# Side work of a routed two-layer kernel moved to three places of a tile, weight splits spread over three tiles, one-hot rows in 16 bit

## The chip, the cores and the metric

The kernel runs on one core of a Trainium2 chip. The metric is the device time of one execution in microseconds (us), lower is better. "PE" is TensorE (matrix multiply), "DVE" is VectorE, "ACT" is ScalarE, "POOL" is GpSimd and "SP" is SyncE, which here only issues transfers.

## What is computed

A short convolution per token, then two mixture-of-experts layers, the first with two experts for a token, the second with one (from the reference, shortened):

```python
# x: (2, 3584, 192), weight_gen: (2, 3584, 8 heads, 7 taps)
w = softmax(weight_gen, axis=-1)
x = einsum('bshk,bskhg->bshg', w, seven_last_tokens(x)).reshape(7168, 192)

# layer 1: w_gate, w_noise (192, 8), noise (7168, 8), w1 (8, 192, 1024), w2 (8, 1024, 192)
noisy = x @ w_gate + log1p(exp(x @ w_noise)) * noise
top2 = two largest of noisy for each token; share = softmax of the two
out[token] += share * (relu(x[token] @ w1[e]) @ w2[e])     # for both experts e

# layer 2: its own w_gate, w1, w2
e = argmax(x @ w_gate); gate = softmax(x @ w_gate)[e]
out[token] = gate * (relu(x[token] @ w1[e]) @ w2[e])
```

## The kernel before

The 7168 tokens are two chunks of 3584. With two layers that makes four **passes**, p = 0 to 3 (layer 1 of chunk 0 and 1, layer 2 of chunk 0 and 1). A pass is a run of **tiles** of 256 rows gathered by expert: 32, 32, 18 and 19 tiles with these inputs, 101 in all, about four tiles for an expert in passes 0 and 1, one to four in passes 2 and 3. Tile j of a pass does this:

- PE forms `ps_h` = rows times w1 in fp32 split in a high and a low part (40 matmuls in four pairs of column groups; after the third pair it runs `side()`), then `ps_y` from `h_hi` and `h_lo` (32 matmuls). After the third of the eight steps of `ps_y` it turns the rows of tile j+1 into `ps_x` (L1372, L1373), once ACT has added to `ps_x_free`.
- ACT copies the four groups of `ps_h` to `h_hi` (L1162), later the turned rows to `xa_hi`, `xb_hh` (L1124, L1125), and `y_lo` (L1184).
- DVE makes `h_lo` of each group (L877), then `xa_lo`, `xb_lo` of the next tile's rows (L866, L867), and adds up `y` (L890). PE's `ps_y` waits for `h_lo`, its next `ps_h` for `xa_lo` and `xb_lo`, its next `ps_y` for `y`.
- POOL gathers the rows of tile j+2 and scatters `y`. SP loads the weights of the expert after next into `w1a_raw`, `w1b_raw`, `w2_raw`, each as soon as DVE has read the raw buffer.

The weights of the next expert are split in the first tile of each expert: the high parts on ACT, the low parts in `split_weights` on DVE (L846, L848, L850).

While a pass runs, DVE, ACT and PE prepare the next one by **side work** tied to the tile number. In pass 0, tiles 0 to 13, DVE convolves two token columns of chunk 1 a tile (`convolve_products` L784 ahead of `h_lo`, `convolve_sums` L794 to L800 ahead of `y`). In passes 1 and 2 seven tiles each combine the results of layer 1, four columns a tile. ACT stages these columns (`stage_columns`, L1097), PE turns them and multiplies them with the gate weights (`turn_columns` L1304, `score_columns`), ACT reads the turned columns back (`read_turned`, L1104) out of `ps_x`. After that come the choice of experts, their counts, `place`, and the marking: for each token a one-hot row over 128 row numbers and 74 tile numbers (`mark`, L727 to L732), which PE multiplies (`find_rows`, `find_some`) into the list of rows. In the front of the kernel, ahead of tile 0, all this is done for pass 0 with nothing beside it.

The order on each engine is written out by hand: `side_a` stands ahead of the `h_lo` of a tile, `side_b` ahead of the `y` of a tile, and the numbers that say in which tile a step stands are

```python
        COUNT = (SCORE[0] + 4, SCORE[1] + 1, SCORE[2] + 1)
        MARK = (COUNT[0] + 2, COUNT[1] + 3, COUNT[2] + 3)
        MARKS = 7
```

Of the kernel before, what the change touches and what calls it, by code (L numbers as in the profile page):

```python
# [5 lines left out]
F32 = mybir.dt.float32  # L6
# [14 lines left out]
def build(nc, x, weight_gen, w_gate1, w_noise, noise, w1_1, w2_1, w_gate2, w1_2, w2_2, out):  # L21
# [28 lines left out]
    with ctx:  # L50
# [16 lines left out]
        iota_f = sb("iota_f", [P, P])  # L67
        iota_h = sb("iota_h", [P, P], F16)
        token_val = sb("token_val", [P, 2 * TP])
# [29 lines left out]
        narrow = [sb(f"narrow{i}", [P, TP]) for i in range(4)]  # L99
# [10 lines left out]
        row_of = sb("row_of", [P, 2, TP])  # L110

        RING = 14
        HOT = P + NA
        hot_ring = taps[0][:, :, :].rearrange("p a k -> p (a k)").bitcast(F16)[:, 0:RING * HOT].rearrange("p (n w) -> p n w", w=HOT)
        hot_all = x_pad[:, :].bitcast(F16)[:, 0:2 * TP * HOT].rearrange("p (n w) -> p n w", w=HOT)
# [29 lines left out]
        y = sb("y", [P, SUB, D])  # L145

# [64 lines left out]
        y_loaded = [sem(f"y_loaded{c}") for c in range(C)]  # L211
        y_loaded_late = [sem(f"y_loaded_late{c}") for c in range(C)]
# [31 lines left out]
        assert 2 * MARKS == RING  # L244
        MARK_STEPS = tuple(TP * choices_of // (2 * MARKS) for choices_of in (2, 1, 1))
# [5 lines left out]
        def hots_before(p):  # L251

            return sum(TP * choices(q) for q in range(p))

# [49 lines left out]
        best1, best2, index, _ = narrow  # L304
# [27 lines left out]
        def _(sp):  # L332
# [36 lines left out]
            def load_y(p):  # L369

                c = p - 1
                sp.wait_ge(y_scattered, (first_tile(sp, p) + 1) * SUBS16)
                sp.wait_ge(found_ready, p + 1)
                for g in range(TP // AHEAD):
                    at = slice(g * AHEAD, (g + 1) * AHEAD)
                    for k in range(2):
                        src = y_rows[k * N + c * S:k * N + (c + 1) * S, :].rearrange("(q t) d -> q t d", q=P)
                        sp.dma_start(results[k][:, at, :], src[:, at, :]).then_inc((y_loaded if g < EARLY else y_loaded_late)[c], 16)

            def side(p, j):  # L380
# [7 lines left out]
                elif p <= C:  # L388
                    with sp.If(j == MARK[p]):
                        for half in range(2):  # L390
                            sp.wait_ge(scaled, 2 * (q - C) + half + 1)
# [58 lines left out]
        def _(pool):  # L450
# [6 lines left out]
            pool.iota(iota_f[:, :], pattern=[[1, P]], base=0, channel_multiplier=0,  # L457
# [85 lines left out]
        def _(dve):  # L543
# [328 lines left out]
            def tile(p, g0, n, j, before_splits, before_results, ahead=True):  # L872
# [12 lines left out]
                if ahead:  # L885
                    split_ahead(p, j)
# [586 lines left out]
```

## Time and profile before

| | |
|---|---|
| time, median of 3 runs | 1273.76 us (1272.84 to 1273.8) |
| the profiled execution | 1273.75 us; span from first to last instruction 1272.0 us |
| PE busy | 1107.1 us, 87% of the span, mean granted clock 0.942 |
| DVE busy | 816.0 us, 64% |
| ACT busy | 530.6 us, 42% |
| POOL busy | 482.1 us, 38% |
| of the chain that ended last | PE 64%, DVE 17%, issue 7%, ACT 5%, DMA 3% |

The granted clock is the share of TensorE's full rate (2.4 GHz) that it was given; it has two levels here, 1.0 and 0.5. A stretch with a mean of 0.93 was at half rate for 14% of its time. Idle time of an engine says little as long as another one sets the pace, so the rows below are taken stage by stage.

### The profile page before, as it was taken

Reading aid. Unit: us, or ns where it says so; the run is one execution under the profiler, and the core shown is the slowest. Engines: PE = TensorE matmul, PEld = TensorE weight load, DVE = VectorE, ACT = ScalarE, POOL = GpSimd, SP = SyncE. Lnnn points to the kernel's source line nnn. Section 1 sums busy time; section 2 is a strip of 40 time slices with the busy share of each in tenths; the row PEclk is TensorE's granted clock in tenths of the full one; section 3 lists DMA queues with packets and bytes.
Section 4 is the critical chain, followed back from the end, with each engine's and each line's share of the span. In section 5 each row is a group of like instructions: output and inputs, shape, how many; then the busy total and the mean of one; then the engine's idle time right before and its main releaser. Section 6 shows DMA issues by size and latency. Waiting matters only on the chain.

```text
span 1272.0 us, 28017 instructions
## 1 busy us (share of the span) xinstructions
PE 1107.1 (87%) x8218; PEld 1067.8 (84%) x8219; DVE 816.0 (64%) x1372; ACT 530.6 (42%) x1037; POOL 482.1 (38%) x621
## 2 busy tenths in 40 slices
PE   3951598988988999999998999997999878999996
PEld 1641588887988999999988999997999878999996
DVE  9979687887467865553567655445654874655552
ACT  2240233434434434464542444435655532554442
POOL 1000253544433535443335444443333443444442
PEclk9975798998998999998998999999999979999998
DMA  7242212133533133631325332238442463443420
GB/s 234 59 146 62 80 47 81 36 95 89 157 95 90 42 104 104 247 115 43 97 76 167 98 106 81 69 103 265 122 115 73 114 203 93 121 138 102 118 83 21
DMA packets 97780, 136.47 MB, mean 107 GB/s; under 512 B 25994, under 2 KB 75981, under 8 KB 97484
## 3 DMA queue, kind: packets, MB, share of 16 engines
q1 hardware_dynamic: 78284, 92.96, 25.4%
q0 software_dynamic: 19456, 43.04, 11.3%
q8 instruction: 18, 0.29, 0.1%
q14 instruction: 22, 0.18, 0.0%
HBM read 104.74 MB, written 34.54 MB: 109 GB/s over the span
## 4 chain that ended last, share of the span: by engine, by line
PE 64%; DVE 17%; issue 7%; ACT 5%; DMA 3%; DVEq 1%; ACTq 1%; POOL 1%; SPq 1%; POOLq 0%; PEldq 0%
PE ps_y L1416 19%; PE ps_y L1417 8%; PE ps_h L1386 6%; PE ps_h L1396 6%; PE ps_h L1390 6%; PE ps_h L1387 6%; PE ps_h L1393 6%; DVE prod L584 3%; PE ps_x L1372 2%; PE ps_x L1373 2%; DVE w_hl L850 2%; DVE prod L596 1%; DMA row<-x_rows,read_now 1%; DMA w1a_raw<-in_moe_w_dram 1%; PE ps_route L1322 1%
## 5 line engine op out<-in xcount | busy, mean ns | idle before, releaser
L1416 PE MATMUL ps_y<-w_hl,h_hi 128*128 128x384 f32 x1480 | 465.3, 377 | 35.0 <-DVE h_lo L877 35.0
L1417 PE MATMUL ps_y<-w_hl,h_lo 128*128 128x192 f32 x1480 | 379.5, 256 | 0.0
L877 DVE SCALAR_TENSOR_TENSOR h_lo<-ps_h,h_hi 128x512 fp32r<-128x512 f32 x404 | 258.0, 684 | 185.3 <-ACT h_hi L1162 184.5
L1162 ACT ACTIVATE h_hi<-ps_h 128x512 fp32r<-128x512 f32 x404 | 219.5, 595 | 322.2 <-PE ps_h L1396 321.9
L1416 PEld LDWEIGHTS ps_y<-w_hl,h_hi 128*128 128x128 f32 x1480 | 290.2, 196 | 40.1 <-DVE h_lo L877 39.5
L1417 PEld LDWEIGHTS ps_y<-w_hl,h_lo 128*128 128x128 f32 x1480 | 294.6, 199 | 0.0
L480 POOL DMA_INDIRECT row<-x_rows,read_now x202 | 205.0, 1015 | 121.0 <-POOL read_now L476 83.5
L1386 PE MATMUL ps_h<-xa_hi,w1a_hi 128*128 128x256 f32 (+1 forms) x808 | 235.7, 292 | 8.2 <-issue 4.0
L1390 PE MATMUL ps_h<-xa_lo,w1a_hi 128*128 128x256 f32 (+1 forms) x808 | 229.8, 284 | 0.2 <-DVE xa_lo L866 0.2
L1387 PE MATMUL ps_h<-xa_hi,w1a_lo 128*128 128x256 f32 (+1 forms) x808 | 229.7, 284 | 0.0
L1393 PE MATMUL ps_h<-xb_hh,w1b_hl 128*128 128x256 f32 (+1 forms) x808 | 229.4, 284 | 0.0
L1396 PE MATMUL ps_h<-xb_lo,w1b_hl 128*128 128x256 f32 (+1 forms) x808 | 229.4, 284 | 0.0
L498 POOL DMA_INDIRECT y_rows<-y,write_now x128 | 140.4, 1097 | 77.2 <-POOL write_now L493 57.7
L1386 PEld LDWEIGHTS ps_h<-xa_hi,w1a_hi 128*128 128x128 f32 x808 | 156.6, 194 | 12.0 <-issue 9.8
L1387 PEld LDWEIGHTS ps_h<-xa_hi,w1a_lo 128*128 128x128 f32 x808 | 157.3, 195 | 0.0
L1390 PEld LDWEIGHTS ps_h<-xa_lo,w1a_hi 128*128 128x128 f32 x808 | 156.9, 194 | 0.4 <-DVE xa_lo L866 0.4
L1393 PEld LDWEIGHTS ps_h<-xb_hh,w1b_hl 128*128 128x128 f32 x808 | 157.0, 194 | 0.0
L1396 PEld LDWEIGHTS ps_h<-xb_lo,w1b_hl 128*128 128x128 f32 x808 | 156.9, 194 | 0.0
L476 POOL COPY read_now<-read_from 128x2 int32 (+1 forms) x101 | 19.0, 188 | 338.8 <-PE ps_x L1373 211.6
L866 DVE TENSOR_TENSOR xa_lo<-ps_x,xa_hi 128x256 fp32r<-128x256 f32 x101 | 42.9, 425 | 132.9 <-ACT xb_hh L1125 132.5
L890 DVE TENSOR_TENSOR y<-ps_y,y_lo 128x384 f32<-128x384 f32 x101 | 56.0, 555 | 95.3 <-ACT y_lo L1184 73.5
L1184 ACT ACTIVATE y_lo<-ps_y 128x384 f32<-128x384 f32 x101 | 49.7, 492 | 160.3 <-PE ps_y L1417 160.2
(182 smaller groups left out, 1329.1 us busy)
## 6 DMA issues: line engine op xcount, KB each, us to landing
w_raw<-in_moe_w_dram SPq DMA_DIRECT2D x32, 768.0 KB, 6.7
w1a_raw<-in_moe_w_dram SPq DMA_DIRECT2D x32, 512.0 KB, 3.6
w1b_raw<-in_moe_w_dram SPq DMA_DIRECT2D x64, 256.0 KB
x_pad<-in_x_dram SPq DMA_DIRECT2D x2, 2688.0 KB, 10.5
x_pad<-y_rows SPq DMA_DIRECT2D x14, 384.0 KB, 3.9
prod<-y_rows SPq DMA_DIRECT2D x14, 384.0 KB, 4.6
x_rows<-tok SPq DMA_DIRECT2D x4, 1344.0 KB, 6.3
row<-x_rows,read_now POOLq DMA_INDIRECT x202
```

Source lines behind the costliest of these rows:

```text
L480: pool.indirect_dma_start(out=row[:, u, :], out_offset=None, in_=x_rows[p], in_offset=bass.IndirectOffsetOnAxis(ap=read_now[:, u:u + 1], a ...
L498: pool.indirect_dma_start(out=dst, out_offset=bass.IndirectOffsetOnAxis(ap=write_now[:, u:u + 1], axis=0), in_=y[:, u, :], in_offset=None, ...
L877: nc.vector.scalar_tensor_tensor(out=h_lo[:, i * GF:(i + 1) * GF, :], in0=ps_h[:, i, :].rearrange("p (f t) -> p f t", f=GF), scalar=0.0, i ...
L890: nc.vector.tensor_tensor(y[:, :, :], ps_y[:, :, 0:D], y_lo[:, :, :], ALU.add).then_inc(y_ready, 1)
L1162: act.activation(h_hi[:, i * GF:(i + 1) * GF, :], ps_h[:, i, :].rearrange("p (f t) -> p f t", f=GF), ACT.Relu).then_inc(h_hi_ready, 1)
L1386: nc.tensor.matmul(dst[f % 2], w1a_hi[b][:, cols], xa_hi[:, 0:rows], start=True, stop=False)
L1387: nc.tensor.matmul(dst[f % 2], w1a_lo[b][:, cols], xa_hi[:, 0:rows], start=False, stop=False)
L1390: nc.tensor.matmul(dst[f % 2], w1a_hi[b][:, cols], xa_lo[:, 0:rows], start=False, stop=False)
L1393: nc.tensor.matmul(dst[f % 2], w1b_hl[b][:, cols], xb_hh[:, 0:rows], start=False, stop=False)
L1396: last = nc.tensor.matmul(dst[f % 2], w1b_hl[b][:, cols], xb_lo[:, 0:rows], start=False, stop=True)
L1416: nc.tensor.matmul(ps_y[:, u, 0:2 * D], h_hi[:, i, cols], w2_hl[b][:, f, :], start=(i == 0), stop=False)
L1417: last = nc.tensor.matmul(ps_y[:, u, 0:D], h_lo[:, i, cols], w2_hl[b][:, f, 0:D], start=False, stop=(i == FC - 1))
```

## The change

The work on DVE gets three places in a tile where it had two: ahead of `h_lo` (`before_splits`), between `h_lo` and the row splits (`after_splits`), and ahead of `y` (`before_results`). The low parts of an expert's three weights are made in three tiles in place of one. ACT reads the turned columns after its second `h_hi` group in place of its fourth. The one-hot rows are made from 16-bit inputs, four columns interleaved, 8 columns a batch in the front and 16 + 12 in one tile later, so that the marking of a pass takes half the tiles. The first expert's weights are split in the convolution of the front, and the loads of layer 1's results are signalled in three parts.

```diff
-        COUNT = (SCORE[0] + 4, SCORE[1] + 1, SCORE[2] + 1)
+        COUNT = (SCORE[0] + 3, SCORE[1] + 1, SCORE[2] + 1)
...
-        MARKS = 7
-        EARLY = 2
+        BATCH = 8
+        FIRST_MARKS = 16
+        EARLY = ((0, 2), (2, 4), (4, TP // AHEAD))
+        MARK_STEPS = (2, 1, 1)
...
+                nc.vector.tensor_tensor(hot[:, :, P:HOT, :], rows_4[:, 0:NA, :].unsqueeze(1).broadcast_to(tiles),
+                                        columns(tile_marks, tiles), ALU.is_equal).then_inc(marked, 1)
...
+            def split_w1_ahead(p, j):
+
+                with dve.If(dve.snap(split_1a_at) == j):
...
+                    split_w1a(s, b)
...
+                    dve.reg_alu(split_2_at, split_1b_at, j + 2, ALU.min)
+                    dve.reg_alu(split_1b_at, split_1b_at, j + 1, ALU.min)
+                with dve.If(dve.snap(split_1b_at) == j):
+                    split_w1b(*ahead())
...
+                after_splits(j)
+                if weights:
+                    split_w1_ahead(p, j)
                 if p >= 2:
                     with dve.If(n > j + 1):
                         split_rows(g0 + j + 1)
                 else:
                     split_rows(g0 + j + 1)
-                if ahead:
-                    split_ahead(p, j)
                 before_results(j)
+                if weights:
+                    split_w2_ahead(j)
...
+            split_w1a(0, 0)
+            split_w1b(0, 0)
+            split_w2(0, 0)
+            dve.reg_mov(expert_ahead, 0)
+            dve.reg_mov(buffer_ahead, 0)
             noisy_values(0)
             choose_first(0)
             choose_second(0)
             rank_tokens(0)
-            split_weights(0, 0)
...
+                    if (c, g) == (0, NB - 3):
+                        split_w1a(0, 0)
+                        split_w1b(0, 0)
+                    if (c, g) == (0, NB - 2):
+                        split_w2(0, 0)
...
-                side_late(p, j)
-                act.sem_inc(ps_x_free, 1)
+                        side_late(p, j)
+                        act.sem_inc(ps_x_free, 1)
```

With the new numbers the steps stand so (tile of the pass; a, b, c are the three places on DVE):

| step | pass 0 | pass 1 | pass 2 |
|---|---|---|---|
| noisy values / first choice | 16b / 16c | 11b | 10b |
| second choice / ranks | 17a / 17b | – / 11c | – / 10c |
| place, parts 0, 1, 2 | 18b, 19a, 19b | 12b, 13a, 13b | 11b, 12a, 12b |
| shares, scaling of the tokens | 22c | 13c; 14a (half), 14b, 14c | 12c; 13a (half), 13b, 13c |
| marking (16 columns in a, 12 in b) | 20, 21 | 15 | 14 |
| list | 22b (was 25) | 16b (was 17) | 15b (was 16) |

What stands on DVE in the loop over the tiles of pass 0 that convolve, before, from the first row split on (`w1a_lo`, `w1b_hl`, `w_hl` are the low parts of the weights, which the branch skips except in the first tile of an expert; the `prod` rows are the sums):

```order
L867 TENSOR_TENSOR xb_lo<-ps_x,xb_hh 128x256
L855 COMPARE_AND_BRANCH
L856 ISA
L846 ISA
L846 TENSOR_TENSOR w1a_lo<-w1a_raw,w1a_hi 128x1024
L847 REGISTER_ALU
L848 ISA
L848 TENSOR_TENSOR w1b_hl<-w1b_raw,w1b_hl 64x1024
L849 REGISTER_ALU
L850 ISA
L850 TENSOR_TENSOR w_hl<-w_raw,w_hl 128x8x192
```

All three stand behind the row splits and ahead of the sums and of `y`. Now, in the same loop of the changed kernel, from the last `h_lo` to the first row split:

```order
L905 SCALAR_TENSOR_TENSOR h_lo<-ps_h,h_hi 128x512
L800 ISA
L801 TENSOR_TENSOR prod<-prod 128x2x576
L873 COMPARE_AND_BRANCH
L874 REGISTER_ALU
L875 ISA
L854 ISA
L854 TENSOR_TENSOR w1a_lo<-w1a_raw,w1a_hi 128x1024
```

The largest of the sums and the `w1a` split (or, one tile later, `w1b`) have moved ahead of the row splits; the `w_hl` split stays ahead of `y` but runs two tiles later. ACT in the same loop, before, from its third `h_hi` to the turned columns (`tok_T` rows):

```order
L1162 ACTIVATE h_hi<-ps_h 128x512
L1161 REGISTER_ALU
L1162 ACTIVATE h_hi<-ps_h 128x512
L1138 COMPARE_AND_BRANCH
L1139 COMPARE_AND_BRANCH
L1103 REGISTER_ALU
L1104 ACTIVATE tok_T<-ps_x 128x256
L1105 ACTIVATE tok_T_b<-ps_x 128x128
```

and in the changed kernel, from the `w1a` copy on:

```order
L1164 ACTIVATE w1a_hi<-w1a_raw 128x1024
L1219 UNCONDITIONAL_BRANCH
L1190 COMPARE_AND_BRANCH
L1191 COMPARE_AND_BRANCH
L1155 REGISTER_ALU
L1156 ACTIVATE tok_T<-ps_x 128x256
L1157 ACTIVATE tok_T_b<-ps_x 128x128
```

The two copies, and what else is in `side_late` (the scores and the counts), now stand between the second and the third `h_hi`.

## Rows read from the trace of the kernel before

**Rows 1.** Windows by stage: us, PE, PEld, DVE, ACT, POOL busy, PEclk, DMA share, GB/s

```profile
139.00:331.60 192.60, 170.26 (x1229) 165.39 (x1230) 153.00 (x202) 76.42 (x172) 84.11 (x89) 0.93 0.29 84
331.60:456.70 125.10, 113.92 (x889) 112.26 (x887) 86.63 (x174) 50.93 (x96) 52.18 (x67) 0.96 0.33 93
456.70:552.50 95.80, 95.64 (x747) 95.12 (x746) 50.42 (x91) 41.27 (x80) 43.90 (x61) 1.00 0.44 142
552.50:641.70 89.20, 84.16 (x633) 82.26 (x631) 43.19 (x79) 49.89 (x107) 31.26 (x43) 0.94 0.26 75
641.70:721.90 80.20, 72.14 (x546) 70.80 (x545) 59.66 (x122) 30.29 (x58) 36.03 (x43) 0.94 0.45 129
864.80:978.70 113.90, 101.70 (x768) 99.26 (x767) 59.73 (x103) 64.63 (x131) 40.34 (x55) 0.96 0.47 137
978.70:1077.70 99.00, 82.67 (x622) 80.62 (x620) 71.00 (x135) 37.33 (x69) 38.85 (x48) 0.93 0.52 146
```

**Rows 2.** Waits of PE: who waited for whom, us in total, times, longest

```profile
PE ps_y L1416 <- DVE h_lo L877: 35.0, 22, 6.2
...
PE ps_x L1372 <- ACTq L1170: 16.1, 21, 4.0
...
PE ps_x L1372 <- DMA row<-x_rows,read_now: 12.8, 5, 7.7
PE ps_x L1304 <- ACT taps L1098: 12.5, 6, 3.1
```

**Rows 3.** Timeline of DVE, two tiles of pass 0: start, us, what, idle before

```profile
253.31 1.22 DVE L846 TENSOR_TENSOR w1a_lo<-w1a_raw,w1a_hi 128x1024 f32 x1
...
257.49 1.35 DVE L794 TENSOR_TENSOR prod<-prod 128x1152 f32<-128x1152 f32 x1
...
260.50 0.55 DVE L890 TENSOR_TENSOR y<-ps_y,y_lo 128x384 f32<-128x384 f32 x1
...
263.91 2.47 DVE L877 SCALAR_TENSOR_TENSOR h_lo<-ps_h,h_hi 128x512 fp32r<-128x512 f32 x4
267.80 0.42 DVE L866 TENSOR_TENSOR xa_lo<-ps_x,xa_hi 128x256 fp32r<-128x256 f32 x1 [1.42 <-ACT xb_hh L1125]
```

**Rows 4.** Windows, one tile and four tiles that convolve (columns as in Rows 1)

```profile
269.70:281.00 11.30, 11.19 (x88) 10.86 (x86) 9.53 (x14) 4.27 (x11) 5.92 (x7) 1.00 0.14 41
254.60:302.90 48.30, 42.03 (x326) 40.78 (x325) 41.78 (x56) 20.59 (x47) 23.46 (x25) 1.00 0.26 74
```

**Rows 5.** Timeline of PE, the tile of 269.7 to 281.0

```profile
269.73 0.30 PE L1386 MATMUL ps_h<-xa_hi,w1a_hi 128*128 128x256 f32 x1
...
275.62 0.44 PE L1416 MATMUL ps_y<-w_hl,h_hi 128*128 128x384 f32 x1
...
280.99 0.24 PE L1386 MATMUL ps_h<-xa_hi,w1a_hi 128*128 128x128 f32 x1
```

**Rows 6.** Timeline of DVE in the front of the kernel

```profile
90.69 0.39 DVE L629 SCALAR_TENSOR_TENSOR lane<-lane 128x224 f32<-128x224 f32 x1 [6.63 <-ACT lane L1063]
...
103.56 0.17 DVE L686 TENSOR_SCALAR halves<-count_sb 128x8 f32<-128x8 f32 x1
...
110.83 0.70 DVE L727 TENSOR_TENSOR taps<-iota_f,tile_of 128x518 f16<-128x518 f32 x1
111.45 1.08 DVE L729 TENSOR_TENSOR taps<-iota_f,row_of 128x896 f16<-128x896 f32 x1
112.45 0.69 DVE L732 TENSOR_TENSOR taps<-taps,token_val 128x518 f16<-128x518 f16 x1
...
129.38 0.23 DVE L759 COPY found<-ps_route 128x74 f32<-128x74 f32 x1 [0.71 <-PE ps_route L1340]
```

**Rows 7.** Timeline of ACT in the front

```profile
100.49 0.18 ACT L1067 ACTIVATE count_sb<-ps_route 128x16 f32<-128x16 f32 x1 [6.66 <-PE ps_route L1331]
```

**Rows 8.** Groups of DVE by line and shape: count, busy us, mean ns, idle before

```profile
L655 DVE TENSOR_TENSOR lane<-lane 128x224 f32<-128x224 f32 x2 | 0.8, 392 | 0.1
...
L646 DVE COPY lane<-logit 128x224 f32<-128x224 f32 x2 | 0.5, 266 | 0.0
```

More of the change, by code:

```diff
@@ L98, in build @@
         share_exp = [noise_sb[:, :].rearrange("p (t e) -> p t e", e=E), lane[2]]
-        narrow = [sb(f"narrow{i}", [P, TP]) for i in range(4)]
+        narrow = [sb(f"narrow{i}", [P, TP]) for i in range(3)]
         count_sb = sb("count_sb", [P, 2, E])
@@ L210, in build @@
         results_seen = sem("results_seen")
-        y_loaded = [sem(f"y_loaded{c}") for c in range(C)]
-        y_loaded_late = [sem(f"y_loaded_late{c}") for c in range(C)]
+        y_loaded = [[sem(f"y_loaded{c}_{part}") for part in range(3)] for c in range(C)]
         w1a_loaded = sem("w1a_loaded")
@@ L253, in hots_before, with marks_before @@
             return sum(TP * choices(q) for q in range(p))
+        def marks_before(p):
+            return 2 * TP // BATCH + sum(2 * choices(q) for q in range(1, p))
         def first_column(p, j, lag):
@@ L373, in load_y @@
                 sp.wait_ge(found_ready, p + 1)
[L374 to L378, printed above, removed]
+                for part, (g0, g1) in enumerate(EARLY):
+                    for g in range(g0, g1):
+                        at = slice(g * AHEAD, (g + 1) * AHEAD)
+                        for k in range(2):
+                            src = y_rows[k * N + c * S:k * N + (c + 1) * S, :].rearrange("(q t) d -> q t d", q=P)
+                            sp.dma_start(results[k][:, at, :], src[:, at, :]).then_inc(y_loaded[c][part], 16)
             def side(p, j):
@@ L863, in split_rows, with split_w2_ahead @@
+            def split_w2_ahead(j):
+                with dve.If(dve.snap(split_2_at) == j):
+                    split_w2(*ahead())
             def split_rows(n):
@@ L870, in nothing, with tile @@
                 pass
-            def tile(p, g0, n, j, before_splits, before_results, ahead=True):
+            def tile(p, g0, n, j, before_splits, after_splits, before_results, weights=True):
                 before_splits(j)
@@ L1080, in weight @@
                 act.wait_ge(shared, c + 1)
-                act.wait_ge(y_loaded[c], EARLY * 32)
-                with act.If(j == FIRST[p] - 1 + EARLY):
-                    act.wait_ge(y_loaded_late[c], (TP // AHEAD - EARLY) * 32)
+                act.wait_ge(y_loaded[c][0], EARLY[0][1] * 32)
+                for part in (1, 2):
+                    with act.If(j == FIRST[p] - 1 + EARLY[part][0]):
+                        act.wait_ge(y_loaded[c][part], (EARLY[part][1] - EARLY[part][0]) * 32)
                 t0 = first_column(p, j, -1)
```

194 lines of the change are left out of this document (100 added, 94 removed).

## The prediction

> **What bounds the kernel now.** I read the stages first [rows 1], because a share of the whole span says little here. In 456.7 to 552.5 us, ten tiles of pass 0 with nothing beside them, PE is busy for 95.64 of 95.80 us at full clock. There PE is the bound and nothing done for DVE or ACT can win. A full tile takes some 9.8 us there, the stretch having one half tile. The stages with side work are different: PE lacks 22.3 us of 192.6 (pass 0, convolving), 11.2 of 125.1 (rest of the side work of pass 0), 5.0 of 89.2 (columns of pass 1), 8.1 of 80.2 (routing of pass 1), 12.2 of 113.9 (columns of pass 2) and 16.3 of 99.0 (routing of pass 2). On top of that the clock is below 1.00 in just these stages. Time lost to half rate is (1 − clock) times the stretch: 13.5, 5.0, 5.4, 4.8, 4.6 and 6.9 us. In the quiet stretch it is 1.00.
>
> The waits of PE [rows 2] say for whom: 35.0 us for `h_lo`, 22 times and up to 6.2 us, which is DVE coming late; 16.1 us for ACT's release of `ps_x` (L1170), 21 times; 12.5 us for staged columns (L1304, partly in the front), which wait in turn for DVE's sums.
>
> Why DVE is late is seen in the timeline [rows 3]. In the first tile of an expert it splits weights from 253.31 to 257.49 (4.2 us), adds sums until 260.50, then `y` (0.5), then the products (2.9 us), and only at 263.91 the first `h_lo`, all with no gap: 10.6 us in one block. One tile later it waits 1.42 us for the turned rows ahead of 267.80. So it has too much between two tiles and nothing to do in the middle of one. A tile without weights takes 11.30 us with PE busy for 11.19 of it, and four tiles with one set of weights take 48.30 us with PE busy for 42.03 [rows 4].
>
> **Front of the kernel.** The low parts of the first weights leave the path. They move to where DVE idles 6.63 us ahead of 90.69 [rows 6] and take 4.2, so they are covered; without that cover they would cost 4.2 again. Their high parts need ACT during the convolution, which is far from full. `place` then starts when ACT has the counts, 100.49 + 0.18 [rows 7], in place of 103.56: −2.85 us.
>
> The marking takes 110.83 to 128.67 (129.38 less the gap of 0.71), 17.8 us for 8 batches [rows 6]. A batch starts its three operations at +0, +0.62 and +1.62, so 518 elements take 0.61 us and 896 take 1.00: 0.075 us fixed and 1.03 ns an element. Now there are 7 batches of 592, 1024 and 592 elements. At one element a cycle, as in all these rows, a batch is 0.69 + 1.13 + 0.69 = 2.5 us, 17.5 in all, nothing won. The other bound is an operation that takes elements at twice that rate: the copy of 224 elements takes 266 ns, the two-input operation 392 [rows 8], and less a common 150 the one needs half of the other. At half the time for an element a batch is 0.38 + 0.60 + 0.38 = 1.36, 9.5 in all: −8.2 us. No row has an operation with two inputs and the output all in 16 bit with a step of one, which the new layout makes of all three, so the rows don't decide. I take the half, since the interleaving is just what makes the innermost step one. One group more in the first constants costs about 0.1. The front: −11.0 us.
>
> The Trainium skill ("Vector Engine (DVE) Microarchitecture Reference", Performance modes) lets an operation with two inputs run at two elements a cycle if inputs and output are all two bytes wide with an innermost step of one, also where a row is read again with step 0. By it the sum is the one that I take. L732, with one 32-bit input, runs at one a cycle, as that page would have it.
>
> **Pass 0, convolving (139.0 to 331.6, 15 tiles).** From one `h_lo` to the next DVE now does: `h_lo` 2.5, first sum 1.4, `w1a` or `w1b` 1.25, row splits 0.7, other sums 1.6, `y` 0.5, products 2.9 = 10.9 us, under PE's 11.3. Of these, first sum and split cover the wait of 1.42, and the row splits then end about when PE's `ps_y` does. With `w_hl` (1.7) in place of `w1a` it is 11.3, equal. A tile with none is 9.6 to 9.9, which sets the two half tiles (seven blocks of 128 rows in experts 1 and 2). So 13 × 11.3 + 2 × 9.9 = 166.7, + 2.4 for half rate at the start, + 5 for waits and half-rate stretches that stay: 174, against 192.6: **−18**. Three branches a tile in place of one are in the 5.
>
> **Pass 0, routing (331.6 to 456.7).** What a place may hold before PE waits follows from PE's tile [rows 5]: `ps_h` takes 5.9 us (269.73 to 275.62), 4.4 without the 1.5 of column work that sets 11.3 apart from 9.8, and `ps_y` 5.4 with the turning of rows. Place a lies between `y` (1.1 us into the tile) and the first `h_lo` (0.6): 2.5 us, an estimate. Place b lies between the last `h_lo` (1.8 into `ps_y`) and the row splits (0.7): 3.0. Place c has what the next a leaves. Steps take 0.42 us each on 224 elements [rows 8], with the wait between two, and 0.2 on small ones. Tile 16: six steps and `w1a` in b, 3.8, PE waits 0.8; its choice in c (2.1) and seven steps in a of tile 17 (3.0): 2.1 late (now up to 4.1). Tile 19: place part 1, 1.0. Marks at half time: 2.5 and 1.9, nothing beyond some 0.4. With the scores, which ACT now does ahead of two `h_hi` (0.5), and 0.5 at a section's start: 5.3 of waits, 1.7 of half rate, against 11.2 + 5.0: **−9**. The list comes three tiles earlier, which nobody waits for: pass 1 starts after tile 31 all the same.
>
> **Passes 1 and 2, columns.** ACT's release comes before `ps_x` is wanted, so its wait goes. Of the 16.1 us [rows 2] some 3 lie in the convolving tiles and are counted above, and 4.0, the longest, stay, since there ACT itself waits for `w1a_raw`, queued behind the loads of layer 1's results on SP, which the change leaves in place. 16.1 − 3 − 4 is **−9**. The two copies end about when the last `ps_h` group does, so `h_hi` isn't later. Three signals in place of two for these loads: ACT hardly waits there, 0.
>
> **Passes 1 and 2, routing.** By the same budget: pass 1, waits of 0.7 (`place` 0 and `w1a` in one tile), 0.4, 1.0 (two quarters of scaling after shares), 0.7, and 0.9 for gathered rows that stays, part of the 5.1 that such waits come to outside the front (12.8 less 7.7) [rows 2]; 1 of half rate. 4.7 against 12.9: **−8.5**. Pass 2: 0.7, 1.6 (all of a one-tile expert's weights), 2.6, 1.0, 0.2, with 2.5 at the pass's end that stays, and 2.5 of half rate: 11 against 23: **−12**.
>
> Transfers: `w_raw` is read two tiles later, so SP loads the next one two tiles later. It is wanted in the next expert's first tile, after its row splits: most of a tile later, enough for four-tile experts, and short by at most 1 us for those of one or two. SP's stores of the scaled tokens in pass 2 now stand behind the `w_raw` load of tile 14, 12 us later, with about one tile to spare before the gathers of pass 3. Without that spare they would add to the 2.5.
>
> **Sum.** 11.0 + 18 + 9 + 9 + 8.5 + 12 = 67.5 off. The profiled execution took 1273.75 us (span 1272.0), the same as the median 1273.76: **1206 us**.
>
> **Rivals.** (1) *Marking stays at one element a cycle.* For it: no row shows otherwise. Front −3.1 in place of −11; in four tiles place a holds 4.8 us and b 3.6 plus a split, 3.3 us of waits each: 13 more. 1206 + 8 + 13 = **1227**. Chance 0.08. (2) *The convolving tiles stay bound by DVE.* Its busy time is not less, and if row splits made late by 1.25 us in three tiles of four hold PE up, an expert takes 47 rather than 44: +12, and the same in the routing tiles +5: **1223**. Against it: PE's `ps_y` is still running then, by the row at 267.80. Chance 0.2. (3) *Slower.* ACT now waits for PE's turning of columns ahead of its third `h_hi`, and PE waits for ACT's staging ahead of that. If this hand-over made `h_lo` late by d in each of the 27 tiles with columns, it would have to be 67.5 / 27 = 2.5 us to cancel all; at 3 us it gives **1287**. Two copies of 0.6 us beside 1.1 us of PE work are far from that. Chance 0.02. (4) *Half rate goes away almost wholly*, since it stands only where PE waits: the 5 + 1.7 + 1 + 2.5 that I keep, and half of the columns' 10 us of half rate: **1191**. Chance 0.15. The Trainium skill ("TensorE: Matmul & The Clock Gate", HAM oscillation) has idle gaps of PE as what sends it back to half rate; the windows agree, 1.00 in the quiet stretch and 0.93 where the waits are.
>
> **How the numbers follow.** My forecast has 0.55, its own range 1199 to 1214. The 8 in 10 range takes rivals 2 and 4 nearly whole: 1191 to 1227. Less than 0.2% (2.5 us) can't be told from no change here. Faster 0.96, same 0.01, slower 0.03.
>
> **What would show it.** Marking operations in the front at 0.38 and 0.60 us start to start; `place` at 100.7; PE's waits for ACT's release down from 16.1 to some 5, for `h_lo` from 35.0 to under 15; convolving tiles of 11.3 us with `w` or without; PEclk of 0.97 and more in that stage. Wrong it would be if a wait for `xa_lo` or for `h_lo` of the third group turned up in most tiles, or if ACT waited for `w_raw`.

## The result, and the profile after

The changed kernel takes 1227.28 us (median of 4 runs, 1223.26 to 1227.79) beside 1273.78 us before (4 runs, 1272.84 to 1275.1). The ratio is 0.9627, 95% interval 0.9605 to 0.965: 46.5 us less, where the prediction has 67.5 less. The profiled execution of the changed kernel is its shortest, 1223.26 us with a span of 1221.5, so the stages below add up to 50.5 us and not to 46.5. The mean granted clock is 0.960 (0.942 before), PE is busy for 90% of the span (87%).

First the windows by stage of the changed kernel, cut at the same tiles as [rows 1], with the quiet tiles of the last pass as a further row (columns as in [rows 1]):

```profile
128.10:296.50 168.40, 163.00 (x1228) 159.71 (x1229) 151.76 (x202) 77.01 (x172) 99.62 (x89) 0.97 0.27 77
296.50:417.90 121.40, 114.83 (x889) 112.41 (x888) 78.67 (x172) 51.20 (x96) 51.10 (x66) 0.99 0.39 111
417.90:515.60 97.70, 96.10 (x746) 95.09 (x745) 49.79 (x81) 41.23 (x80) 47.10 (x61) 1.00 0.49 153
515.60:595.90 80.30, 78.78 (x633) 78.11 (x632) 42.45 (x79) 50.41 (x107) 34.31 (x43) 1.00 0.26 74
595.90:674.40 78.50, 71.14 (x546) 69.33 (x545) 54.20 (x119) 30.52 (x58) 36.26 (x42) 0.98 0.42 126
817.90:921.80 103.90, 97.71 (x768) 96.57 (x767) 59.97 (x103) 64.94 (x131) 48.99 (x55) 0.98 0.48 150
921.80:1021.70 99.90, 88.19 (x622) 86.19 (x620) 66.13 (x130) 37.48 (x69) 39.19 (x48) 0.90 0.47 137
1021.70:1221.50 199.80, 179.86 (x1376) 176.89 (x1376) 101.59 (x154) 85.74 (x153) 94.35 (x113) 0.97 0.35 97
```

The same last 19 tiles in the kernel before, which no row of the first part shows:

```profile
1077.70:1272.00 194.30, 178.77 (x1376) 176.70 (x1376) 101.41 (x154) 85.71 (x153) 83.43 (x113) 0.97 0.35 96
```

Set against the terms of the sum, in us of the profiled executions:

| stage | before | after | measured | predicted |
|---|---|---|---|---|
| front | 139.0 | 128.1 | −10.9 | −11.0 |
| pass 0, convolving | 192.6 | 168.4 | −24.2 | −18 |
| pass 0, routing | 125.1 | 121.4 | −3.7 | −9 |
| pass 0, quiet tiles | 95.8 | 97.7 | +1.9 | 0 |
| pass 1, columns | 89.2 | 80.3 | −8.9 | −9, both passes |
| pass 1, routing | 80.2 | 78.5 | −1.7 | −8.5 |
| pass 1, quiet tiles (721.9 to 864.8 before, 674.4 to 817.9 after) | 142.9 | 143.5 | +0.6 | 0 |
| pass 2, columns | 113.9 | 103.9 | −10.0 | (above) |
| pass 2, routing | 99.0 | 99.9 | +0.9 | −12 |
| last 19 tiles | 194.3 | 199.8 | +5.5 | 0 |

So the front came out as worked out, the stages with columns gave 43.1 where 27 were expected, the three routing stages 4.5 where 29.5 were expected, and the quiet tiles and the last pass lost 8.0 that the prediction put at nothing. Who PE waits for now, over the whole span:

```profile
PE ps_x L1423 <- DMA row<-x_rows,read_now: 21.7, 15, 7.7
...
PE ps_y L1467 <- DVE h_lo L905: 11.7, 17, 2.4
PE ps_h L1441 <- DVE xa_lo L894: 11.5, 12, 1.8
PE ps_h L1437 <- issue: 5.1, 7, 2.5
PE ps_h L1437 <- DVE w1b_hl L860: 2.8, 3, 1.7
PE ps_x L1353 <- ACT taps L1150: 2.1, 3, 0.8
```

The wait for `h_lo` fell from 35.0 to 11.7 us, the one for ACT's release (16.1) is gone, the one for staged columns fell from 12.5 to 2.1 [rows 2]. Two are new or have grown: 11.5 us for `xa_lo`, the split of the rows, and 21.7 us for gathered rows (12.8 before, 7.7 of each in the front).

The timeline of DVE shows the new wait in the making, at the end of tile 16, which still holds the noise of routing (start us, us, what, idle before):

```profile
317.93 0.39 DVE L645 TENSOR_TENSOR lane<-lane,logit 128x224 f32<-128x224 f32 x1
319.05 1.23 DVE L854 TENSOR_TENSOR w1a_lo<-w1a_raw,w1a_hi 128x1024 f32 x1 [0.72 <-DVE lane L645]
320.19 0.42 DVE L894 TENSOR_TENSOR xa_lo<-ps_x,xa_hi 128x256 fp32r<-128x256 f32 x1
```

and PE at the start of tile 17:

```profile
318.44 0.30 PE L1437 MATMUL ps_h<-xa_hi,w1a_hi 128*128 128x256 f32 x1
318.58 0.28 PE L1438 MATMUL ps_h<-xa_hi,w1a_lo 128*128 128x256 f32 x1
320.66 0.38 PE L1441 MATMUL ps_h<-xa_lo,w1a_hi 128*128 128x256 f32 x1 [1.80 <-DVE xa_lo L894]
320.88 0.28 PE L1444 MATMUL ps_h<-xb_hh,w1b_hl 128*128 128x256 f32 x1
321.00 0.47 PE L1447 MATMUL ps_h<-xb_lo,w1b_hl 128*128 128x256 f32 x1
321.27 0.42 PE L1437 MATMUL ps_h<-xa_hi,w1a_hi 128*128 128x256 f32 x1
321.49 0.41 PE L1438 MATMUL ps_h<-xa_hi,w1a_lo 128*128 128x256 f32 x1
```

PE is ready for `xa_lo` at 318.86 and gets it at 320.61. In between stand 0.72 us without any work and 1.23 us for `w1a`, which is wanted only at the next expert. In the order of instructions only a branch, a register operation and the waits ahead of `w1a` stand in these 0.72 us, and ACT had made `w1a_hi` by 314.04 us, so I put them down to the branch. In experiment 6, where the row splits stand ahead of the same branch, DVE shows no idle time there. The starts of the matmuls from 321.27 us on are 0.21 to 0.22 us apart, where those at 320.88 and 321.00 are 0.12 apart: half clock follows the wait.

The marking, in the timeline of DVE in the front, is what the prediction asked for, 0.38 and 0.60 us from start to start:

```profile
108.04 0.47 DVE L739 TENSOR_TENSOR prod<-rows,tile_mark 128x592 f16<-128x592 f16 x1
108.42 0.68 DVE L741 TENSOR_TENSOR prod<-rows,row_mark 128x1024 f16<-128x1024 f16 x1
109.02 0.46 DVE L744 TENSOR_TENSOR prod<-prod,token_val 128x592 f16<-128x592 f16 x1
109.40 0.46 DVE L739 TENSOR_TENSOR prod<-rows,tile_mark 128x592 f16<-128x592 f16 x1
```

### The profile page after: what moved, and what is told of

It is laid out like the page before. It is cut to its first block, busy times and chain, and to the rows that moved or that the text cites. A ratio compares the mean times of both kernels' runs of the same rounds, so it can differ in the third digit from the quotient of the medians.

```text
span 1221.5 us, 28357 instructions
## 1 busy us (share of the span) xinstructions
PE 1097.5 (90%) x8218; PEld 1059.8 (87%) x8219; DVE 789.2 (65%) x1350; ACT 532.6 (44%) x1037; POOL 527.7 (43%) x621
## 4 chain that ended last, share of the span: by engine, by line
PE 59%; DVE 18%; issue 9%; DMA 7%; ACT 2%; DVEq 2%; POOL 1%; ACTq 0%; POOLq 0%; SPq 0%; PEldq 0%
PE ps_y L1467 16%; PE ps_y L1468 7%; DMA row<-x_rows,read_now 6%; PE ps_h L1437 6%; PE ps_h L1441 6%; PE ps_h L1447 6%; PE ps_h L1444 6%; PE ps_h L1438 5%; DVE prod L590 3%; DVE h_lo L905 2%; PE ps_x L1423 2%; DVE prod L602 1%; PE ps_x L1424 1%; PE ps_route L1371 1%; DVE prod L791 1%
## 5 line engine op out<-in xcount | busy, mean ns | idle before, releaser
L1467 PE MATMUL ps_y<-w_hl,h_hi 128*128 128x384 f32 x1480 | 450.6, 368 | 12.8 <-DVE h_lo L905 11.7
L1468 PE MATMUL ps_y<-w_hl,h_lo 128*128 128x192 f32 x1480 | 373.4, 252 | 0.0
L1467 PEld LDWEIGHTS ps_y<-w_hl,h_hi 128*128 128x128 f32 x1480 | 281.8, 190 | 17.8 <-DVE h_lo L905 16.5
L1468 PEld LDWEIGHTS ps_y<-w_hl,h_lo 128*128 128x128 f32 x1480 | 286.3, 193 | 0.0
L486 POOL DMA_INDIRECT row<-x_rows,read_now x202 | 229.7, 1137 | 119.6 <-POOL read_now L482 81.0
L1441 PE MATMUL ps_h<-xa_lo,w1a_hi 128*128 128x256 f32 (+1 forms) x808 | 232.0, 287 | 11.5 <-DVE xa_lo L894 11.5
L1447 PE MATMUL ps_h<-xb_lo,w1b_hl 128*128 128x256 f32 (+1 forms) x808 | 231.9, 287 | 0.0
L482 POOL COPY read_now<-read_from 128x2 int32 (+1 forms) x101 | 44.8, 444 | 367.6 <-PE ps_x L1424 251.6
L1441 PEld LDWEIGHTS ps_h<-xa_lo,w1a_hi 128*128 128x128 f32 x808 | 157.6, 195 | 14.1 <-DVE xa_lo L894 13.9
L1437 PEld LDWEIGHTS ps_h<-xa_hi,w1a_hi 128*128 128x128 f32 x808 | 157.6, 195 | 14.0 <-issue 11.3
L504 POOL DMA_INDIRECT y_rows<-y,write_now x128 | 136.2, 1064 | 77.2 <-POOL write_now L499 49.6
L504 POOL DMA_INDIRECT out_dram<-y,write_now x74 | 76.1, 1029 | 45.3 <-POOL write_now L499 23.9
```

The source lines that it names most:

```text
L486: pool.indirect_dma_start(out=row[:, u, :], out_offset=None, in_=x_rows[p], in_offset=bass.IndirectOffsetOnAxis(ap=read_now[:, u:u + 1], a ...
L504: pool.indirect_dma_start(out=dst, out_offset=bass.IndirectOffsetOnAxis(ap=write_now[:, u:u + 1], axis=0), in_=y[:, u, :], in_offset=None, ...
L1437: nc.tensor.matmul(dst[f % 2], w1a_hi[b][:, cols], xa_hi[:, 0:rows], start=True, stop=False)
L1441: nc.tensor.matmul(dst[f % 2], w1a_hi[b][:, cols], xa_lo[:, 0:rows], start=False, stop=False)
L1447: last = nc.tensor.matmul(dst[f % 2], w1b_hl[b][:, cols], xb_lo[:, 0:rows], start=False, stop=True)
L1467: nc.tensor.matmul(ps_y[:, u, 0:2 * D], h_hi[:, i, cols], w2_hl[b][:, f, :], start=(i == 0), stop=False)
```

## The experiments

Four suspects: the early split of `w1a` and `w1b`; the find, in which PE reads one-hot columns that are now interleaved by four; GpSimd's small copy of row numbers, which takes longer now; and the parts of the change each on its own. Every kernel ran in 4 runs or more beside runs of the kernel before on the same chip; where kernels of different groups are compared, the ratios to the kernel before are the safer numbers. Where times of stages and tiles are compared, they come from the one profiled execution of each kernel, cut at the same tiles. Line numbers differ by up to 14 between the kernels. DVE's three places for its other work, the three signals for the loads and the new batches of marks were not tried by themselves.

### 1. Control with asserted bounds

```diff
         _, row_of = nc.values_load_multi_w_load_instructions(
-            table[p][0:1, bass.ds(e * 4, 4)], engines=[eng.engine], min_val=0, max_val=PASSES * MAXT,
-            skip_runtime_bounds_check_because="place() bounds them")
+            table[p][0:1, bass.ds(e * 4, 4)], engines=[eng.engine], min_val=0, max_val=PASSES * MAXT)
```

> The changed kernel, with one addition that the further kernels have too: the bounds of the loops, loaded from the table of tiles, are asserted by each engine when it loads them. Every theory: 1227 us, within 2 us, a ratio of 0.963 to the kernel before; more than 1230 would mean that the assertions cost something and that the others must be read against this run and not against the changed kernel.

It took 1261.33 us (ratio 0.9924, 0.9898 to 0.9949): 34 us more than the changed kernel, so the expectation failed. By the ratios it is 38 us more. PE's first wait:

```profile
PE ps_h L1435 <- issue: 27.9, 18, 3.6
```

"Issue" is time in which PE's queue waits for nothing that the profile shows, here the loads and assertions of an expert's bounds; it was 5.1 us, 7 times. Experiments 2 to 4 carry the same assertions and are read against this one.

### 2. The splits of w1 behind the row splits

```diff
                 after_splits(j)
-                if weights:
-                    split_w1_ahead(p, j)
                 if p >= 2:
                     with dve.If(n > j + 1):
                         split_rows(g0 + j + 1)
                 else:
                     split_rows(g0 + j + 1)
+                if weights:
+                    split_w1_ahead(p, j)
                 before_results(j)
```

> As e1_control, but the low halves of w1a and w1b are made behind the row splits and no longer ahead of them. Theory 1, the place ahead of the row splits is overfull and makes them late: TensorE's wait for xa_lo falls from 11.5 us to under 3 us, the tiles of the columns and of routing get shorter, and the time is 1217 to 1221 us. Rival, the missing part is not there but in what TensorE does itself (the find of the marked columns, the half clock): the wait for xa_lo goes, the waits for h_lo or w1b_lo take its place, and the time stays at 1225 to 1229 us. Second rival, the wait before the sum of y is what decides: the splits now delay y, the wait for ps_y grows from its few us by 5 us or more, and the time is 1230 to 1235 us.

1247.41 us (ratio 0.9807, 0.9782 to 0.9832), 13.9 us under its control. The wait for `xa_lo` falls from 8.2 us in the control to 0.4. Theory 1 holds in that the early splits cost time, and the gain is larger than it said.

### 3. Two columns interleaved

```diff
-        MARKS = 4
+        MARKS = 2
```

> As e1_control, but two columns are interleaved and not four, so that a column that TensorE reads has its elements 4 bytes apart and not 8. Theory 2, TensorE pays for the distance: the matmuls of the find, 86 ns from start to start with four interleaved against 46 ns in the kernel before, come to 46 to 66 ns, a find of 28 columns falls from 2.4 us to 1.3 to 1.9 us, and the time is 1222 to 1225 us, while DVE's marking keeps its 0.38 and 0.60 us for an operation. Rival, the marking needs runs of four elements for its pace: its operations go back to 0.6 and 1.0 us, the place after the front is 6 to 8 us late, and the time is 1233 to 1237 us. If neither, 1227 us.

1256.63 us (ratio 0.9889, 0.9864 to 0.9913), 4.7 us under its control by the medians; the two intervals just overlap, so the gain is not clear of noise. DVE's marking keeps its pace:

```profile
108.68 0.46 DVE L737 TENSOR_TENSOR prod<-rows,tile_mark 128x592 f16<-128x592 f16 x1
109.06 0.69 DVE L739 TENSOR_TENSOR prod<-rows,row_mark 128x1024 f16<-128x1024 f16 x1
109.66 0.46 DVE L742 TENSOR_TENSOR prod<-prod,token_val 128x592 f16<-128x592 f16 x1
```

So an innermost run of two 16-bit elements is enough for half the time per element. What it gives to PE is shown with experiment 9; from start to start PE's rows have 70 ns there and 34 in the kernel before, not the 86 and 46 of the expectation.

### 4. ScalarE's columns at the end of the tile again

```diff
-                        side_late(p, j)
-                        act.sem_inc(ps_x_free, 1)
+                side_late(p, j)
+                act.sem_inc(ps_x_free, 1)
```

(in ACT's tile: from behind the second `h_hi` group to behind the fourth.)

> As e1_control, but ScalarE again works on the columns at the end of a tile, behind the release of the row's PSUM, as in the kernel before, and all else is as changed. My prediction's step: the columns' part is worth 9 us in passes 1 and 2, so 1236 us. By the tiles measured since (18.9 us gone in the columns of passes 1 and 2) it is worth up to twice that: 1240 to 1246 us, with TensorE's waits for the release back at 10 to 16 us. Rival, the 18.9 us come from DVE's weight splits spread over three tiles, and ScalarE's move is worth little: 1227 to 1231 us.

1268.28 us (ratio 0.9974, 0.9951 to 0.9998), 7.0 us over its control, between the expectation and the rival. The wait for the release is back:

```profile
PE ps_x L1421 <- ACTq L1220: 13.0, 22, 1.4
```

By the starts of tiles the columns of passes 1 and 2 are 4.2 and 3.0 us longer than in the control, the convolving tiles 4.5.

### 5. Control with a maximum in place of the assertions

```diff
+        def start(eng, v):
+
+            if eng.engine not in starts:
+                starts[eng.engine] = eng.alloc_register("start")
+            eng.reg_alu(starts[eng.engine], v, 0, ALU.max)
+            return eng.snap(starts[eng.engine], min_val=0, max_val=MAXT - 1)
...
-                with act.Fori(b0, b1) as j:
+                with act.Fori(start(act, b0), b1) as j:
```

(and so for the other loops over an expert's tiles.)

> The changed kernel again, now with the start of each loop over an expert's tiles held at 0 or above by one register operation (a maximum) in place of the assertions of e1_control. If the assertions are what cost 34 us there (TensorE's waits put down to issue went from 5.1 to 27.9 us), this is 1227 to 1233 us; if every extra register operation at a new expert costs as much, 1240 us or more.

1226.59 us (ratio 0.9609, 0.9586 to 0.9631): the same as the changed kernel. So it is the assertions that cost the 34 us (by the ratios, 38 to 40). Experiments 6 to 12 have this form.

### 6. The splits of w1 behind the row splits, without assertions

The edit of experiment 2 on experiment 5.

> As e5_control_max, but the low halves of w1a and w1b are made behind the row splits, as in e2_w1_late, which was 14 us faster than its control. If the early splits cost the changed kernel as much where no assertion stands between the tiles, this is 12 to 16 us under e5_control_max, about 1215 us, with no wait for xa_lo of over 0.3 us. Rival, most of the 14 us came from the meeting of the splits with the assertions at a new expert: 3 to 7 us under the control, the wait for xa_lo's share alone.

1217.32 us (ratio 0.9542, 0.9508 to 0.9576): 9.3 us under its control, between the two expectations. The longest wait for `xa_lo` is 1.9 us, where under 0.3 was expected. The waits of PE:

```profile
PE ps_y L1476 <- DVE h_lo L914: 17.1, 18, 3.3
...
PE ps_x L1432 <- DMA row<-x_rows,read_now: 13.4, 10, 7.7
...
PE ps_h L1446 <- DVE w1b_hl L869: 6.6, 5, 2.5
PE ps_h L1450 <- DVE xa_lo L903: 2.5, 3, 1.9
```

The wait for `xa_lo` falls from 12.1 to 2.5 us and the one for rows from 21.5 to 13.4; `h_lo` takes back 4.4 and `w1b` 3.8. By the starts of its tiles the gain lies in the last 19 tiles (201.2 to 197.1 us), in pass 1's routing (78.4 to 75.2), in pass 0's routing and quiet tiles (1.1 and 1.2) and pass 2's routing (0.9), and not in the convolving tiles (168.1 and 168.0).

Two things limit this reading. In the routing stages of passes 0 and 2 the waits of PE do not get less in sum (6.7 us in both kernels, 11.7 and 11.4): in pass 0 the 3.1 us for `xa_lo` go and those for `h_lo` grow from 2.5 to 6.2. Only in pass 1 they do, 7.6 to 3.6. And the last 19 tiles are not stable from run to run: experiment 8, which changes nothing in them, takes 197.0 us there where this control takes 201.2. What does go with the move in those tiles is the wait for gathered rows. It is 3.3 to 7.3 us in the changed kernel and experiments 1, 3, 4, 5 and 8, and 0.6, 0.7 and 1.2 in 2, 6 and 9.

### 7. All three splits in one tile

```diff
                     split_w1a(s, b)
+                    split_w1b(s, b)
+                    split_w2(s, b)
...
-                    dve.reg_sub(split_1b_at, split_1a_at, 1)
-                    dve.reg_alu(split_2_at, split_1b_at, j + 2, ALU.min)
-                    dve.reg_alu(split_1b_at, split_1b_at, j + 1, ALU.min)
-                with dve.If(dve.snap(split_1b_at) == j):
-                    split_w1b(*ahead())
```

(on experiment 6, and `split_w2_ahead` left empty.)

> As e6_w1_late_max, but an expert's three weight splits stand in one row behind the row splits, in the tile where w1a's now stands, and are no longer spread over three tiles. Theory, the spread is what keeps DVE in time for the next tile's h_lo (that wait was 35.0 us in the kernel before and 11.7 us in the changed one): the wait comes back to 20 to 35 us and the time is 8 to 15 us over e6_w1_late_max. Rival, the three places for the side work did that and the spread is worth nothing by itself: within 3 us of e6_w1_late_max.

1232.87 us (ratio 0.9648, 0.9627 to 0.9669), 15.6 us over experiment 6, just above the 8 to 15 that were expected, so the theory holds. The wait for `h_lo`:

```profile
PE ps_y L1472 <- DVE h_lo L910: 25.0, 13, 6.1
```

The convolving tiles take 179.8 us for 168.0, tiles 1, 5, 9 and 13, which hold the splits, being 13.8 to 16.3 us long where all others stay under 13.3. The routing of pass 1 takes 80.5 for 75.2. The columns of passes 1 and 2 stay as they are (80.4 for 80.6 and 106.3 for 105.9), so the rival of experiment 4 falls, that the spread shortened those. The last 19 tiles, which have no side work, take 194.0 for 197.1, less than that stage differs between kernels with the same code there. So spreading pays where DVE convolves; that it costs anything where a tile has no side work isn't shown.

### 8. Marks in 32 bit

```diff
-        token_val = sb("token_val", [P, 2 * TP], F16)
+        token_val = sb("token_val", [P, 2 * TP])
...
-        tile_mark = sb("tile_mark", [P, 2, TP], F16)
-        row_mark = sb("row_mark", [P, 2, TP], F16)
+        tile_mark = sb("tile_mark", [P, 2, TP])
+        row_mark = sb("row_mark", [P, 2, TP])
```

> As e5_control_max, but the marks and the token values that the one-hot rows are compared with are 32 bit wide; the rows themselves stay 16 bit and interleaved by four. My prediction's step, half the time per element needs all operands in 16 bit: the marking goes from 0.38 and 0.60 us back to about 0.6 and 1.0 us for an operation, the front is 7 to 9 us longer, the tiles with marks in them 1 to 4 us, and the time is 8 to 13 us over the control. Rival, the width of the operand that is repeated does not matter: within 2 us of the control.

1244.69 us (ratio 0.9754, 0.9734 to 0.9775), 18.1 us over its control, more than expected. The marking in the front:

```profile
108.71 0.77 DVE L748 TENSOR_TENSOR prod<-rows,tile_mark 128x592 f16<-128x592 f16 x1
109.40 1.22 DVE L750 TENSOR_TENSOR prod<-rows,row_mark 128x1024 f16<-128x1024 f16 x1
110.54 0.77 DVE L753 TENSOR_TENSOR prod<-prod,token_val 128x592 f16<-128x592 f16 x1
111.22 0.77 DVE L748 TENSOR_TENSOR prod<-rows,tile_mark 128x592 f16<-128x592 f16 x1
```

From start to start 0.69 and 1.14 us, twice the time per element, though only the repeated operand is wide. (The rows print it as f16; the second input's type is not in them.) The front is 9.5 us longer, the routing stages 5.0, 3.7 and 3.5, while the last 19 tiles are 4.2 shorter.

### 9. Two columns interleaved and the splits of w1 late

Experiments 3 and 6 in one, without assertions.

> e6_w1_late_max and e3_pairs in one: the low halves of w1a and w1b behind the row splits, and two columns interleaved in place of four. If the two gains lie in different tiles they add: 1217.3 less 4.7 us, about 1212.5 us, with the find's matmuls at 35 to 37 ns from start to start. Rival, the find was hidden once the splits were moved: 1216 to 1218 us.

1216.21 us (ratio 0.9546, 0.9492 to 0.9601): the time of experiment 6, so the rival holds. In PE's timeline a find of 28 columns, first of the changed kernel, then of this one:

```profile
368.70 2.15 PE L1385 MATMUL ps_route<-x_pad 128*128 128x74 f16 x28
```

```profile
367.62 1.18 PE L1394 MATMUL ps_route<-x_pad 128*128 128x74 f16 x28
```

From start to start a column takes 70 ns with four interleaved, 37 ns with two (108 pairs of starts each) and 34 ns in the kernel before, where they lie one behind the other. Both operands of these matmuls are interleaved, the one that is loaded as weights and the one that streams; which of them costs the time isn't shown. In the two tiles of pass 0 with a find, 11.84 and 11.79 us became 10.86 each, and 11.79 became 10.93 in pass 1; in the routing of pass 2 PE waits for as much more (11.5 to 13.2 us), and the stage stays at 99.0. The span is 2.3 us shorter than in experiment 6, the median 1.1, the ratio no better. The cost on PE is shown; a gain in time from taking it away is not.

### 10. ScalarE's columns in the middle of the tile, alone

The edit of experiment 4 the other way round, on the kernel before.

> The kernel before, with one part of the change alone: ScalarE works on the columns in the middle of a tile, ahead of the release of the row's PSUM, not behind it. Theory, the waits for that release (16.1 us) are a cost of their own: they go, and the time is 7 to 16 us under 1274 us, so 1258 to 1267 us. Rival, VectorE is what the tiles of the columns wait for in the kernel before (h_lo 35.0 us), and the release's waits only turn into more of those: 1271 to 1274 us.

1254.69 us (ratio 0.9829, 0.9771 to 0.9888): 19.6 us less than the kernel before (14 to 29 by the interval), where 7 to 16 were expected. The profiled execution is the longest of the four, with a span 15.2 us shorter. Of PE's waits:

```profile
PE ps_y L1425 <- DVE h_lo L886: 30.5, 20, 6.2
...
PE ps_x L1381 <- ACTq L1179: 2.4, 1, 2.4
```

13.7 us of waits for the release are gone and `h_lo` did not take them over: the theory holds in kind and gives more than it said, and the rival falls. By the starts of tiles 7.4 us are in the convolving tiles and 6.9 and 7.3 in the columns of passes 1 and 2, with 4.1 given back in pass 1's routing. Convolving tiles without splits, 11.27 us in the kernel before, are 10.8 to 11.0 here.

### 11 and 12. An operation with two inputs, and with one, beside GpSimd's copy

```diff
+                if quiet:
+                    extra = spare[:, :].rearrange("p (a w) -> p a w", w=P)
+                    ones_7 = ones[:, :].unsqueeze(1).broadcast_to([P, 7, P])
+                    nc.vector.tensor_tensor(extra, ones_7, ones_7, ALU.add)
                 if p >= 2:
                     with dve.If(n > j + 1):
                         split_rows(g0 + j + 1)
```

(on the kernel before; `quiet` is set in tiles without side work; the last has `nc.vector.tensor_scalar(extra, ones_7, 1.0, None, ALU.add)`. Nothing reads the result.)

> The kernel before, with an operation added that nothing reads: in the tiles of passes 0 to 2 that have no side work, VectorE adds two 896-element operands from SBUF (about 0.95 us) between its h_lo and its row splits, where the changed kernel has the splits of w1a and w1b. Theory 3, GpSimd's small copy of the next row numbers (188 ns on average in the kernel before, 444 ns in the changed one) stands still while VectorE reads two operands from SBUF: in these tiles the copy goes from 0.19 to 0.6 to 1.0 us. Rival, the copy is long for another reason (its own input arrives late, a DMA): it stays at 0.19 us. The time: 0 to 5 us over the kernel before.

> As e11_extra_two_inputs, but the added operation has one operand from SBUF and a constant (896 elements, 0.5 to 0.95 us). Theory 3: the copy stays at 0.19 us beside it, and the time is 0 to 3 us over the kernel before. Rival, any VectorE operation on SBUF holds GpSimd up: the copy is as long as in e11_extra_two_inputs.

1276.59 us (ratio 1.0, 0.9972 to 1.0029) and 1274.4 us (ratio 1.0014, 0.9979 to 1.0048): no time that can be told from none. The groups of DVE and POOL by line, first with two inputs:

```profile
L486 POOL COPY read_now<-read_from 128x2 int32 (+1 forms) x101 | 25.1, 249 | 347.3 <-PE ps_x L1387 219.4 <-DVE write_to L781 127.4 <-issue 0.4
L893 DVE TENSOR_TENSOR spare<-ones 128x896 f16<-128x896 f32 x21 | 22.7, 1082 | 0.0
```

and with one:

```profile
L893 DVE TENSOR_SCALAR spare<-ones 128x896 f16<-128x896 f32 x21 | 22.6, 1076 | 0.0
...
L486 POOL COPY read_now<-read_from 128x2 int32 (+1 forms) x101 | 19.0, 188 | 344.4 <-PE ps_x L1387 215.8 <-DVE write_to L781 127.2 <-issue 1.2
```

Both operations last 1.08 us and come 21 times, at the same place. The 15 copies that overlap one at all take 596 ns on average with two inputs and 186 ns with one. Three of the 15 only touch its end and take 187 ns or less; the other twelve take 565 to 1098 ns with two inputs, and each ends within 0.05 us of the operation. Theory 3 holds for the mechanism, and in these tiles it costs nothing that can be measured.

## Why the prediction was right and where it was not

The direction is right and 46.5 us of 67.5 came, but 1227.28 us lies at the very end of the stated range (1191 to 1227) and outside the forecast's own (1199 to 1214). The sum is also better than its terms: the stages with columns gave 16 us too much and the routing stages 25 too little.

**Front.** Right in every part: `place` starts at 100.75, the marking takes 9.5 us, the stage loses 10.9 for 11.0. The one disputed price, half the time per element, is settled by experiment 8, where one 32-bit operand is enough to lose it. The Trainium skill ("Vector Engine (DVE) Microarchitecture Reference", Performance modes) gives an operation with two inputs two elements a cycle only where both inputs and the output are two bytes wide. The traces agree on both sides, 0.38 us for 592 elements all in 16 bit and 0.69 with one operand of 32 bit. What I undervalued is the same step in the tiles: experiment 8 is 18.1 us slower, 8.6 of it outside the front, where its expectation had 1 to 4.

**Pass 0, convolving.** The mechanism is right: but for tiles 0, 3 and 4 (12.2, 13.9 and 12.3 us) the full tiles take 10.8 to 11.5 us with or without splits, the half tiles 9.3 and 9.6. Experiment 7 shows that the spread of the splits carries 11.8 us of this stage. The waits and half clock that I left, 7.4 us, were rather too few: 5.4 us of waits and 5.1 of half clock (0.03 of 168.4) remain. What was mis-sized is the price of a full tile. I took 11.3 us from the kernel before, and less these 10.5 us the 13 full tiles take 10.7 each. Experiment 10 shows where part of that comes from: with ScalarE's move alone such a tile falls from 11.27 to 10.8 to 11.0, and the stage gives 7.4 us, where I had counted some 3 us of waits for the release.

**Columns of passes 1 and 2.** The waits of PE fell from 5.0 to 1.5 us and from 12.2 to 6.2, 9.5 us in all for the 9 of the term, but that match is partly luck. The wait for ACT's release is gone wholly in these stages, 13.2 us, where I kept 4.0 (1.6 and 2.0 are left in experiments 5 and 6); and in pass 2 the wait for gathered rows, which I did not count, grew from 1.2 to 4.6. The clock was mis-sized: the stages lost 5.4 and 4.6 us to half rate [rows 1], and now 0.0 and 2.1. I had seen it in the rows and given it to rival 4 alone. Here the two went together, 18.9 us of time for 9.5 of waits; in experiment 10 the same stages give 14.2 us of time for 10.8 of waits. So ScalarE's move is worth 14.2 of the 18.9 us on the kernel before, and 7.2 when it is taken out of the changed kernel (experiment 4). What the rest is due to isn't shown.

**Routing, the step that failed.** It is the budget of the three places: what a place may hold before PE waits was worked out from a tile without routing work, half clock was put at little, and 29.5 us were expected where 4.5 came. (The term of pass 1 is also 0.3 too large by its own figures, 12.9 less 4.7 being 8.2.) The windows say what stands in the place of the missing 25 us. PE waits for 25.6 us in the three stages where 17.6 were left in the sum. Half rate takes 12.8 us (1.2, 1.6 and 10.0) where 5.2 were left. The find, put at nothing, takes 3.9 more. The remaining 5 us no row here attributes.

One such place can be followed. "Place b lies between the last `h_lo` and the row splits: 3.0" let me price six steps and `w1a` in pass 0's tile 16 at a wait of 0.8; it is 1.80, and the sum of durations left out the 0.72 us without work ahead of the split. Experiments 2 and 6 show that the early splits of `w1a` and `w1b` cost time, 9.3 us without assertions. But of these only 5.2 lie in the three routing stages, 3.2 of them in pass 1, and in passes 0 and 2 PE waits as long as before, in part for `h_lo` and `w1b` in place of `xa_lo`. With the find set right as well (experiment 9) it is 6.3. So the two causes that were tested explain a quarter of what is missing, and the rest of the routing stays open. I had named "a wait for `xa_lo` in most tiles" as what would prove me wrong; it comes in 12 of 101. Rival 2, late row splits, has the right mechanism in the wrong tiles: in the convolving ones, where I placed it, moving the splits changes nothing (168.1 and 168.0).

**The find.** With four columns interleaved each of PE's small matmuls takes twice as long, 1.0 us more for 28 columns and 3.9 for the four finds beside tiles. How much of it is time stays open between 1.1 us (experiment 9 against 6) and 4.7 (3 against 1), neither clear of noise.

**Pass 2, routing,** is the largest miss. PE's waits fell from 16.3 to 11.7 us, but half rate costs 10.0 (0.10 of 99.9) where it cost 6.9, and the find adds about 1. So here the clock did not follow the sum of the waits; why, no run shows. No kernel tried gets the stage under 98 us: experiment 6 has 99.0, experiment 7 98.3. The waits that stay are again for `h_lo`, `xa_lo` and `w1b`, in tiles that hold routing steps and splits of short experts together; whether another order of the steps would shorten them wasn't tried.

**Gathered rows, and the last 19 tiles.** The prediction lets these waits stay as they were. PE's waits for rows outside the front grew from 5.1 to 14.0 us and are 5.7 in experiment 6. In the last 19 tiles PE waits for `xa_lo` only 0.2 us; what makes them longer is rows, before and after:

```profile
PE ps_x L1372 <- DMA row<-x_rows,read_now: 1.2, 1, 1.2
PE ps_x L1423 <- DMA row<-x_rows,read_now: 6.0, 4, 2.1
```

GpSimd's copy ahead of the gathers takes 444 ns on average over all tiles where it took 188, and 254 in experiment 6. That the copy stands still beside two-input operations of DVE is shown, and that these waits go with the place of the splits too. But a copy is at most 1.0 us longer (1.2 for 0.2), and single waits reach 2.1 us in these tiles. How much of the 9 us is due to the copy, and how much to tiles that end later, isn't shown.

The measured time is near those of rivals 1 and 2, though for neither's reason in its own place: the marking runs at the double pace, and the convolving tiles are short. Half rate, rival 4's subject, did go from most stages and came back in one.

## What to carry to other kernels

A piece of work in the middle of a tile is not free because the engine has time there: count what is due next on it, with the branches ahead, and put last what is wanted last (the weights of the next expert behind the rows of the next tile, 9.3 us here). Spread work over tiles where each tile is full (11.8 us in the tiles that convolve); elsewhere it gave nothing or little. A budget of durations from quiet tiles did not hold in full ones: it left out idle time ahead of a branch, waits that turn up at the next operand, and the half clock. And a layout made for the engine that writes is read by another: two interleaved columns gave DVE the whole gain of four, at half the price on TensorE. The fastest versions here are experiments 6 and 9, 1217.3 and 1216.2 us, 0.8 to 0.9% under the changed kernel by their ratios.

## What I had not expected of the hardware

- **Interleaved 16-bit columns on TensorE:** 34 ns for a column in a row, 37 ns with elements 4 bytes apart, 70 ns with 8 bytes, for the same 128 x 74 matmul with its weight load.
- **GpSimd's 128 x 2 copy** takes 186 to 188 ns alone or beside a DVE operation with one SBUF input, and up to 1.1 us beside one with two (1.08 us long), ending within 0.05 us of it.
- **Runtime assertions on loaded bounds** cost 34 us over 32 sections of experts (experiment 1); a maximum of a register in their place costs nothing that can be measured (experiment 5).
